# Expert stage: an absent tile is passed by a semaphore instruction on TensorE, with a semaphore for each place of a tile

**Trace summary.** One profiled execution on the slowest core, in us unless ns is written; L12 is line 12 of the kernel. 1 busy time (PEld: TensorE's weight loads), 2 busy tenths in 40 slices (PEclk: granted clock), 3 DMA queues, 4 the chain that ended last, 5 costly groups with the idle time before them and its releaser, 6 DMA issues. The chain is left out here.

```text
span 676.5 us, 12923 instructions
## 1 busy us (share of the span) xinstructions
PE 627.2 (93%) x4541; PEld 559.4 (83%) x4541; DVE 439.5 (65%) x902; ACT 404.4 (60%) x793; POOL 274.8 (41%) x242
## 2 busy tenths in 40 slices
PE   2999999999999999989999999863999999999995
PEld 2889999999999999868777888652998988988984
DVE  4588888888888888476777667622655526556620
ACT  3588888888888898546344554331455535445521
POOL 4457676767878767457342121011021010120111
PEclk9999999999999999999999999995999999999998
DMA  5576676766576630075000000005886455765400
GB/s 145 148 210 187 160 195 162 195 157 181 150 189 155 189 95 1 1 230 206 17 31 16 16 16 34 16 19 168 328 258 217 143 191 202 240 227 191 146 22 14
DMA packets 45061, 92.44 MB, mean 137 GB/s; under 512 B 10558, under 2 KB 12734, under 8 KB 44992
## 3 DMA queue, kind: packets, MB, share of 16 engines
q1 hardware_dynamic: 42112, 85.21, 42.8%
q0 software_dynamic: 2880, 6.31, 2.5%
HBM read 53.71 MB, written 18.91 MB: 107 GB/s over the span
## 5 line engine op out<-in xcount | busy, mean ns | idle before, releaser
L584 DVE TENSOR_TENSOR p_lo<-lnt_ps,p_hi 128x384 f16<-128x384 f32 x192 | 105.0, 550 | 25.3 <-ACT p_hi L450 25.3
L450 ACT ACTIVATE p_hi<-lnt_ps 128x384 f16<-128x384 f32 x192 | 91.5, 488 | 37.4 <-PE lnt_ps L703 36.9
L579 DVE TENSOR_REDUCE neg_max<-h_ps 128x1 f32<-128x768 f32 x96 | 91.6, 954 | 25.1 <-PE h_ps L692 24.5
L1249 POOL DMA_INDIRECT out<-x_t,info x24 | 26.0, 1084 | 181.5 <-ACT x_t L1258 130.0
L703 PE MATMUL lnt_ps<-consts,p_exp 128*128 128x128 f32 x576 | 93.9, 278 | 2.6 <-DVE p_lo L584 2.5
L692 PE MATMUL h_ps<-KK,QQ 128*128 128x384 f32 x384 | 92.7, 365 | 3.9 <-DMA KK<-mask_rows 3.9
L715 PE MATMUL one_ps<-v_cut,p_hi 128*128 128x192 bf16 x576 | 90.0, 246 | 0.7 <-ACT pv_sb L450 0.7
L474 ACT ACTIVATE p_exp<-h_ps,neg_max 128x768 f32<-128x768 f32 x96 | 86.6, 902 | 5.6 <-DVE neg_max L579 5.6
L716 PE MATMUL one_ps<-v_cut,p_lo 128*128 128x128 bf16 x576 | 87.4, 219 | 0.0
L703 PEld LDWEIGHTS lnt_ps<-consts,p_exp 128*128 128x128 f32 x576 | 70.3, 145 | 11.9 <-issue 6.1
L692 PEld LDWEIGHTS h_ps<-KK,QQ 128*128 128x128 f32 x384 | 64.0, 194 | 4.1 <-issue 4.1
(11 more groups left out here) (208 smaller groups left out, 1581.5 us busy)
## 6 DMA issues: line engine op xcount, KB each, us to landing
w_raw<-in_w SPq DMA_DIRECT2D x40, 512.0 KB, 4.6
x_t<-in_w SPq DMA_DIRECT2D x24, 512.0 KB, 4.2
x_sorted<-empty_row SPq DMA_DIRECT2D x24, 257.0 KB, 4.8
QQ<-qk_hi SPq DMA_DIRECT2D x32, 192.0 KB, 3.2
KK<-qk_hi SPq DMA_DIRECT2D x32, 192.0 KB, 3.6
x_t<-x_sorted SPq DMA_DIRECT2D x24, 256.0 KB, 4.7
qk<-in_qT SPq DMA_DIRECT2D x16, 192.0 KB, 4.2
qk<-in_kT SPq DMA_DIRECT2D x16, 192.0 KB, 4.3
```

The lines of the kernel that those rows point to most:

```text
L450: return nc.scalar.activation(out, in_, ACT.Copy, **kw)
L579: V.tensor_reduce(neg_max[:, g % PB:g % PB + 1], both(s_ps[g % 2]), AX.XY, ALU.max, negate=True).then_inc(max_done, 1)
L584: V.tensor_tensor(p_lo[g % PB][:, TH * i:TH * (i + 1), :], t_ps[i][:, 0:HALF].rearrange("p (k q) -> p k q", q=P), p_hi[g % PB][:, TH * i:T ...
L1249: nc.gpsimd.indirect_dma_start(a["out"], bass.IndirectOffsetOnAxis(ap=info[:, g, 0:1].bitcast(U32), axis=0), y[b][:, :], None, bounds_chec ...
```

**Starting point.**

- time, median of 3 runs: 677.5 us (677.47 to 679.0)
- span of the profiled execution: 676.5 us
- TensorE matmul busy, whole span: 627.2 us (93%)
- VectorE / ScalarE busy, whole span: 65% / 60%
- 484 to 513 us: TensorE / ScalarE / VectorE busy: 29.00 / 15.99 / 17.76 us of 29
- the same stretch: granted TensorE clock: 1.00
- expert stage: about 462 us to the end

**Task.**

```python
def _moe2_ref(x, w_gate, w1, w2, capacity):
    ...
    for i in range(N):                       # N = 1536 tokens, 8 experts, capacity 384
        e = expert_idx[i]
        if counts[e] < capacity:
            disp[e, counts[e]] = x[i]
            ...
    h = np.maximum(np.einsum('ecd,edf->ecf', disp, w1), 0.0)
    y = np.einsum('ecf,efd->ecd', h, w2)
    ...
    for i in range(N):
        if keep[i]:
            out[i] = gate_w[i] * y[expert_idx[i], pos[i]]
```

**Modification.** On TensorE, the one-column matmul and the wait ahead of it give way to a bare increment of the semaphore. `xt_full` and `y_full` become three semaphores each, one for each place t of a tile; who waited for one count of `y_full` over all tiles of an expert now waits for all three.

```diff
-        xt_full, xs_hi_done, xs_lo_done = sem("ext_full"), sem("ex_hi_done"), sem("ex_lo_done")
+        xt_full = [sem(f"ext_full{t}") for t in range(CT)]
+        xs_hi_done, xs_lo_done = sem("ex_hi_done"), sem("ex_lo_done")
-        y_full, y_done, y_clear = sem("ey_full"), sem("ey_done"), sem("y_clear")
+        y_full = [sem(f"ey_full{t}") for t in range(CT)]
+        y_done, y_clear = sem("ey_done"), sem("y_clear")
...
+        def all_down(eng, e):
+            for t in range(CT):
+                eng.wait_ge(y_full[t], e + 1)
...
# load_x, on the DMA queue
-                    sp.wait_ge(xt_full, g - XB + 1)
+                    sp.wait_ge(xt_full[(g - XB) % CT], (g - XB) // CT + 1)
...
# cut_hi, on ScalarE
-                    act.wait_ge(y_full, CT * (e - 1))
+                    all_down(act, e - 2)
# pair_high and triple_high, on ScalarE
-                    act.wait_ge(y_full, CT * e)
+                    all_down(act, e - 1)
# x_high and weigh, on ScalarE
-                act.wait_ge(xt_full, g + 1)
+                act.wait_ge(xt_full[t], e + 1)
-                act.wait_ge(y_full, g + 1)
+                act.wait_ge(y_full[g % CT], g // CT + 1)
...
# turn_x and down, on TensorE
-                ins.then_inc(xt_full, 1)
+                ins.then_inc(xt_full[g % CT], 1)
-                ins.then_inc(y_full, 1)
+                ins.then_inc(y_full[t], 1)
...
-            def pass_in_order(bank, signal):
-                mm(bank[0:1, 0:1], ident[:, 0:1], ident[:, 0:1], start=True, stop=True).then_inc(signal, 1)
...
                 with pe.Else():
-                    pe.wait_ge(xs_lo_done, g - 1)
-                    pass_in_order(xt_ps[g % 2], xt_full)
+                    pe.sem_inc(xt_full[g % CT], 1)
...
                     with pe.Else():
-                        if g + t >= 2:
-                            pe.wait_ge(y_done, g + t - 1)
-                        pass_in_order(y_ps[(g + t) % 2], y_full)
+                        pe.sem_inc(y_full[t], 1)
```

**Predicted.** TensorE was taken to bound the expert stage. A gain of 12 x 0.32 = 3.8 us, less a few tenths for a jump not quite hidden, gave 674.0 us, with a range of 672.8 to 676.8.

**Effect.** Change in run time: -0.62%.

| | before | changed |
|---|---|---|
| time, median of 20 runs | 678.9 us | 674.6 us |
| ratio | | 0.9938, 95% interval 0.9923 to 0.9954 |
| the profiled execution: time / span | – / 676.5 us | 674.7 / 672.9 us |
| TensorE matmul records | 4541 | 4511 |

The kernel is faster by 0.62% (0.46 to 0.77), which at 678.9 us is 4.2 us (3.1 to 5.2). One of the 20 executions of the changed kernel took 1584.0 us, at a granted clock of 1.00 and without a trace; it is left out of the ratio, the 19 others lay between 672.5 and 678.4 us, and whether it belongs to this kernel or to the chip stays open.

A forecast was written before the change was run, and what follows sets the result against it.

The forecast's parts named there:

- The price of a pass, 0.32 us: On TensorE around 490 us: one absent tile delays the second matmul behind it from 490.31 to 490.63, about 0.32 us.
- The number of passes that count, 12 of 15: Expert stage: of 15 passes, two behind the last real matmul and the first, in the starting wait, bring no gain.
- The branch is hidden: TensorE at a present tile: its branches show no gap, 548.99 to 549.22 being plain spacing, so the branch is hidden.
- The few tenths: TensorE at an absent tile: a few tenths of a us off the 3.8 us gain for a jump not quite hidden.
- The cost belongs to the small matmul: TensorE at an absent tile: since the branch is hidden, the about 0.32 us belongs to the small matmul.
- ScalarE's extra waits: ScalarE, some 24 more waits an expert: counted as nothing, as it is busy 16 of 29 us and TensorE hardly waits.
- The way to a slower kernel: TensorE: semaphore instruction holds back the next weight load, 0.45 us late, giving 679.1 us; slower by over 0.3%: chance 0.04.
- The split of the 0.32 us: TensorE around one absent tile: 0.10 us before the small matmul, 0.12 in it, 0.10 behind it.

**Why the prediction was right.**

A pass is here TensorE's way over one absent tile. The main cause of the outcome is that 12 one-column matmuls, one in each pass that counts, left TensorE's order. Each held up the stream of real matmuls by 0.32 us in a stage where TensorE alone sets the end. Between the first turn of the next expert's tokens and the last w2 matmul the chain went from 183.94 to 180.15 us, 3.79 us less. With only that matmul and its waits put back into the changed kernel, this stretch of the chain took 183.97 us.

- **The price of a pass, 0.32 us.** The prediction read it from the starts of the matmuls around one pass (one started at 490.63 where 490.31 was due) and took it for all. The mean over 12 came out as 3.79 / 12 = 0.32 us, the single ones between 0.27 and 0.36.
- **The number of passes that count, 12 of 15.** It set aside one in the wait at the start of the stage and two behind the last real matmul. The chain of waits before holds exactly 12 between the first turn and the last w2 matmul, and the tail behind that matmul is 8.7 us in both kernels.
- **The branch is hidden.** It argued from a present tile, where 548.99 to 549.22 is the plain distance across branches. After the change an absent tile shows the same 0.23 us (490.06 to 490.29). The few tenths that it took off for a jump that is not quite hidden were not needed: its 674.0 us is 3.5 below the 677.5 that it started from, where the ratio gives 4.2 (3.1 to 5.2) and the chain 3.8.
- **The cost belongs to the small matmul, not to the waits ahead of it.** With those waits put back ahead of the semaphore instruction the stretch was 180.16 us, the changed kernel's own.
- **ScalarE's extra waits cost nothing.** With the split semaphores but the old matmul the stretch differed from that of the kernel before by 0.03 us in 184.
- **The way to a slower kernel did not come.** It was that the new instruction holds back the next weight load until the matmul ahead has ended, priced at 0.45 us a pass. The increment doesn't: the distance across it is 0.23 us. A drain comes nearest to that case, and by it the price was too low: with a drain in the increment's place a pass cost 0.81 us and the kernel took 1.0079 times the time before (1.0041 to 1.0116). Of the terms of that price, no run shows the 0.1 us for the increment.
- **The split of the 0.32 us.** The prediction put 0.10 before the small matmul, 0.12 in it and 0.10 behind it. The total held, the middle term was too large as a price of the matmul itself. A second one-column matmul behind the first added only 0.06 us; if the first costs the same, 0.26 of the 0.32 us lay in coming from the real matmuls to the small one and back. With a small matmul of the neighbours' kind (float32r, 128 columns of weights, two moving columns) a pass cost 0.11 us in all.

The absolute time lies at 674.6 us, 0.6 above the forecast. That it came so near is partly luck: the kernel before came out at 678.9 us over 20 runs, where the forecast started from 677.5 over three, and the same gain taken from 678.9 would have given 675.4. What the prediction earned is the gain: 3.5 us forecast, 3.8 by the chain.

**What to carry to other kernels.**

Where one engine runs without a gap, price an instruction by the starts of the full-size ones around it, and find a place in the same trace where it is absent: the difference of the distances is its price, here 0.32 us for a matmul of which a second one behind it added 0.06. If a signal stands for no work, let the sequencer raise it, and give it a semaphore whose other users are far away in the engine's order (here at least 120 matmuls, about 17 us), since no run shows that the increment comes after the work ahead of it; do not use a drain, which cost more than the matmul it would replace. If it must stay a matmul, try one of the same kind as its neighbours.

**What the runs showed of the hardware.**

- A small matmul unlike its neighbours costs far more than its own slot. Between float32r matmuls with 128 columns of weights, a plain float32 matmul with one column cost 0.32 us, of which a second one behind it added 0.06; a float32r one with 128 columns of weights and two moving columns cost 0.11 us. Whether the type or the number of columns makes the difference stays open, since one run changed both.
- Jumps to the other branch and a bare semaphore increment cost nothing behind a full stream of matmuls: the distance across them stayed 0.23 us, and waits that stood ahead of the increment left the stretch at 180.16 us against 180.15.
- A drain on TensorE cost 0.81 us in the mean, far more than the 0.39 us of the matmul it waits for. Around 490 us, 0.61 of the 1.01 us from start to start is an empty array. The profile has no record of the drain on TensorE, so how the 0.61 divides into waiting, the increment and refilling can't be read.
- The first expert's 96 w1 matmuls took between 13.08 and 13.86 us in the eight profiled executions. They start at a granted clock of 0.50 (1.2 GHz), behind a time in which TensorE was mostly idle (busy for 1.33 of the 10 us from 455 us in the changed kernel), and the clock rises to 1.00 (2.4 GHz) while TensorE is busy throughout. In the changed kernel they started at 471.00 and the granted clock was 1.00 from 474 us on: 13.08 us. In the run with two one-column matmuls they started at 472.37, and the clock was still 0.50 from 474 to 476 us and 0.72 from 476 to 478: 13.86 us. That is a small part of the spread of the times. A larger part lies ahead of them: they started between 467.97 and 472.37 us in the eight executions, and at 471.00 and 470.16 in the two of the changed kernel. No run shows why.
